# A fused attention and two-layer MoE kernel: streamed tiles placed at multiples of 64 bytes, and later attention tiles, weight splits and scalings put at other steps

## The chip, the cores and the metric

The kernel runs on one core of one Trainium2 chip. The metric is the device time of one execution in microseconds (us); the profile is of one further execution on the same core. The engines are named as in the profile: PE (TensorE's matmuls), PEld (its weight loads), DVE (VectorE), ACT (ScalarE), POOL (GpSimd), SP (the queue that issues most DMAs).

## The reference

Three layers follow one another, all in float32: a sparse attention, a gated layer and a squared-ReLU layer.

```python
scores_l = scale * q @ k^T, kept where |pos_q - pos_k| < 16        # (2, 8, 768, 768), head size 64
scores_s = scale * q @ k_sum^T + log(32)                           # 24 block maxima of k per head
a = softmax(concat(scores_l, scores_s));  x = a @ concat(v, block means of v)
x = attn_out reshaped to 1536 tokens x 512
xn = x / sqrt(mean(x*x) + 1e-6) * rms_g
x = (silu(xn @ w_gate) * (xn @ w_val)) @ w_out                     # 512 -> 1536 -> 512
h = max(x @ w_in, 0);  out = (s * h * h + b) @ w_out2              # 512 -> 2048 -> 512
```

## The kernel before

**Tokens.** The 1536 tokens are 12 tiles of 128 (tile number `tau`). Tiles 0 to 3 are the first chunk: their attention runs first, then the MLP layers run on these 512 tokens (stages 1 to 4). The attention of tiles 4 to 11 is not a stage of its own: its pieces are put between the matmuls of stages 1 to 3. When stage 4 is done, the remaining 1024 tokens go through the same two layers in a second form (`pair_product`, seven products of half-size blocks instead of eight), and then through `down_wide` and `out_wide_tile`.

**Products.** Each weight is split into a rounded high part and a low part, each activation too, and a product is three matmuls: high by high, low by high, high by low (`product`, L583 to L585). In stages 1 to 3 the weights are the stationary operand and the activations are streamed, 256 or 512 columns at a time: `x_hi`, `x_lo` in stages 1 and 3, `hid_rounded` in stage 2. In stage 4 and in `out_wide_tile` the activations are stationary and the weights `w_hi`, `w_lo` are streamed. In `pair_product` the streamed tile is `parts`; in `down_wide` it is `x_rows_rounded` (first four blocks) or `parts` (the other eight) for the high part and `hid_rounded` for the low part.

**Steps.** The order around the change is written out by hand. Stage 1 has 48 steps of two products, the first 16 on 256 columns; stage 2 has steps 48 to 71 (`QUARTERS` = 48), stage 3 steps 72 to 103 (`WIDE_AT` = 72), stage 4 begins at step 104. On every engine, a function `attention_steps(s)` is called at each step and issues the attention pieces whose turn it is; the engines are in order, so what stands behind a waiting instruction waits too. A later tile with base step `b` (list `BASES`) takes this way, with j the pair of heads (0 to 3):

- PE at `b`: `scores`. DVE at `b` to `b`+3: `mask_pair` (L1502). ACT at `b`+1 to `b`+4: `exp_pair` (L1023).
- DVE at `b`+3 (pairs 0, 1) and `b`+5 (pairs 2, 3): `invert_sums` (L1513, L1515). POOL at the same steps: `normalise` (L2053), two instructions a pair.
- PE at `b`+5 (pairs 0, 1) and `b`+7 (pairs 2, 3), one step more for tile 4: `turn_probs` (L536, three transposes a pair into the banks `turns` and `attn_out`). ACT copies the result (L1034), and PE multiplies it with the values (`pv`) as the next tile begins.
- ACT in the next tile's steps: `square_x` (L1040) and `scale_g` (L1048, four instructions). Of the last tile, the mean of squares (L568) is taken in stage 4.

**Weights.** Slot n of a ring of four is loaded by SP, then rounded by POOL (`w_high`, L2077, writes `w_hi`), then DVE takes the rest (`w_low`, L1475, writes `w_lo`; it waits for `w_hi`). SP loads slot n+4 when `w_low(n)` is done. Both are called two slots ahead of PE. POOL calls `w_high` at every third step in stage 2 and every fourth in stage 3, after `attention_steps` of that step.

**Places.** Tiles are placed one behind the other, each at a multiple of 32 bytes of its partition. In the built program the streamed tiles and their weights begin here (bytes; the remainder by 64 behind it):

| tile | before | changed |
|---|---|---|
| `w_hi`, `w_lo` | 17536 (0), 35968 (0) | the same |
| `hid_rounded`, `x_rows_rounded` | 54400 (0), 119936 (0) | the same |
| `x_hi`, `x_lo` | 144608 (32), 152800 (32) | 144640 (0), 152832 (0) |
| `parts` | 144608 (32) | 144640 (0) |
| `ident`, `pT`, `k_win` (attention) | all 32 | all 0 |

Their rows and blocks are whole multiples of 1024 or 2048 bytes, so each matmul's first byte has the remainder of its tile.

Of the kernel before, what the change touches and what calls it, by code (L numbers as in the profile page):

```python
# [11 lines left out]
P = 128  # L12
BLOCK, WINDOW = 32, 16
# [3 lines left out]
AHEAD = 2  # L17
# [5 lines left out]
def attention_moe_program(nc, q_t, k_t, v_t, v_win, w_up, w_down, w_down_pairs, g_cols, w_up2, w_down2, s2, b2, out, B, H, S, D):  # L23
# [3 lines left out]
    NB = S // BLOCK  # L27
# [22 lines left out]
    S_AT, M_AT, E_AT = 0, (0, 1, 2, 3), (1, 2, 3, 4)  # L50
    I_AT, N_AT, WINDOW_AT, T_AT = (3, 5), (3, 3, 5, 5), 8, (5, 5, 7, 7)
    PV_AT, SQ_AT, XG_AT, RED_AT = (10, 0), (10, 0), (11, 4), (11, 1)
    ONES_AT, EPS_AT, POW_AT, SPREAD_AT, XN_AT = (14, 5), (14, 5), (14, 5), (16, 7), (17, 8)

    BASES = (7, 19, 33, 45, 57, 69, 81, 93)
    K_AT = (23, 25, 26, 28)
    FIRST_FULL = ((5, 4), (14, 5))
    VSUM_AT, V_TURN_AT = (1, 3), 30

    GATE_AT, VALUE_AT = (4, 5, 6, 7), (2, 3, 0, 1)  # L60
    WT = (NT - TILES) * P
# [9 lines left out]
    with ExitStack() as ctx:  # L71
# [3 lines left out]
        def sb(name, shape, dt=F32):  # L75
            return ctx.enter_context(nc.sbuf_tensor(name, shape, dt))
# [15 lines left out]
        elem = [sb(f"elem{i}", [P, TC]) for i in range(4)]  # L92
        g_col = sb("g_col", [P, KC])
        s_col, b_col = sb("s_col", [P, 1]), sb("b_col", [P, 1])


        early = ExitStack()

        def sb_early(name, shape, dt=F32):
            return early.enter_context(nc.sbuf_tensor(name, shape, dt))  # L100
# [4 lines left out]
        k_win = [sb_early(f"k_win{i}", [P, NPAIR, SW]) for i in range(2)]  # L105
        qT = [sb_early(f"qT{i}", [P, NPAIR, P]) for i in range(3)]
        v_all = sb_early("v_all", [P, NPAIR * S])
        block_of = sb_early("block_of", [P, NB + BLOCK - 4])
        v_sums = sb_early("v_sums", [P, NPAIR, P])
        v_a = [sb_early(f"v_a{i}", [P, 2, NPAIR, D]) for i in range(2)]  # L110
        v_b = [sb_early(f"v_b{i}", [P, NPAIR, 2, D]) for i in range(2)]
        masks = sb_early("masks", [P, 3, KW])
        probs = sb_early("probs", [P, NPAIR, 2, SW])
        pT = [sb_early(f"pT{j}", [P, 3, P]) for j in range(NPAIR)]
# [117 lines left out]
        def values_at(s, steps):  # L232

            alone, joined = steps
            return [TILES + i for i, base in enumerate(BASES)
                    if s == (BASES[i + 1] + joined if TILES + i + 1 not in (PER_B, NT) else base + alone)]

# [765 lines left out]
        def _(act):  # L1003
# [15 lines left out]
            def exp_pair(tau, j):  # L1019
                act.wait_ge(masked, NPAIR * tau + j + 1)  # L1020
                for e in range(2):
                    h, p_h = 2 * j + e, probs_of(tau, j)[:, e, 0:KW]
                    last = act.activation(p_h, p_h, ACT.Exp, bias=neg_max[side(tau)][:, h:h + 1], scale=-1.0,  # L1023
                                          accum_out=row_sum[side(tau)][:, h:h + 1])
                last.then_inc(exp_done, 1)
# [17 lines left out]
            def scale_g(tau):  # L1043
                if tau == 0:
                    act.wait_ge(consts_in, 48)
                after(act, x1_lo_ready, min(tau - 1, TILES))
                for j in range(KC):
                    last = act.activation(xn(tau)[:, j, :], out_bank(tau)[:, j * P:(j + 1) * P], ACT.Copy,  # L1048
                                          scale=g_col[:, j:j + 1])
                last.then_inc(xg_ready, 1)  # L1050
# [43 lines left out]
            def attention_steps(s):  # L1094

                for tau in values_at(s, SQ_AT):
                    square_x(tau)
                for tau in values_at(s, XG_AT):
                    scale_g(tau)
                for j in range(NPAIR):  # L1100
                    for tau in turns_at(s, j):
                        copy_pT(tau, j, (PT, O)[j % 2])
                for j in range(NPAIR):
                    for tau in at_step(s, E_AT[j]):
                        exp_pair(tau, j)
                if s == V_TURN_AT + 1:
                    place_v_sums(1, 0)
                    place_v_sums(1, 1)
# [361 lines left out]
        def _(dve):  # L1470
            def w_low(n):

                if n < SLOTS:
                    dve.wait_ge(w_hi_ready, n + 1)
                    dve.tensor_tensor(lo_at(n), raw_at(n), hi_at(n).bitcast(F32), ALU.subtract).then_inc(w_lo_ready, 1)  # L1475
# [112 lines left out]
            def g_low(u):  # L1588
                dve.wait_ge(g_hi_ready, u + 1)
                dve.scalar_tensor_tensor(out=hid_lo(u, ALL), in0=elem[u % 4][:, :], scalar=b_col[:, :],  # L1590
                                         in1=hid_hi(u, ALL).bitcast(F32), op0=ALU.add, op1=ALU.subtract).then_inc(g_lo_ready, 1)
# [266 lines left out]
            h_low(PIECES[-1])  # L1858
            for s in range(QUARTERS, WIDE_AT):
                attention_steps(s)  # L1860
                if s % 3 == 0:
                    w_low(SLOT2 + (s - QUARTERS) // 3 + AHEAD)
                if s % 6 == 1 and s > QUARTERS + 1:
                    x2_low((s - QUARTERS) // 6 - 1)
            x2_low(KC - 1)
            for u in range(F2):
                attention_steps(WIDE_AT + 2 * u)
                if u % 2 == 0:
                    w_low(SLOT3 + u // 2 + AHEAD)
                if u > 0:  # L1870
                    scaled_square(u - 1)
                attention_steps(WIDE_AT + 2 * u + 1)
                if u > 1:
                    g_low(u - 2)
            scaled_square(F2 - 1)
            g_low(F2 - 2)
            g_low(F2 - 1)
# [339 lines left out]
```

## Time and profile before

| what | value |
|---|---|
| device time, median of 3 runs | 640.11 us (639.83 to 640.74) |
| the profiled execution: time, span | 638.3 us, 636.4 us |
| PE busy, share of the span | 620.1 us, 97% |
| DVE, ACT, POOL busy | 409.2, 298.8, 108.9 us |
| granted TensorE clock, mean | 0.997 |

The span is from the first to the last instruction of the program. Busy time of PE is modelled: each matmul is shown longer than the step to the next one, so the step from start to start, or the count in a stretch without waits, tells more than the busy share.

### The profile page before, as it was taken

The numbers are of one execution on the slowest core, as the hardware profiler recorded it, in microseconds if no ns is written. First come the engines' busy times: TensorE is split into PE (matmuls) and PEld (weight loads), VectorE is DVE, ScalarE is ACT, GpSimd is POOL, SyncE is SP. The second block draws the span as 40 slices with busy tenths as digits, with TensorE's granted clock in tenths as the row PEclk, the third lists the DMA queues.
The fourth block names the chain that finished last, engine by engine and source line by source line (L and its number), as shares of the span: only waits on it lengthen the run. The fifth ranks groups of instructions, "written<-read, shape, count | busy, mean of one in ns | idle before, by whom it ended". The sixth has DMA issues, their size and how long they took to land.

```text
span 636.4 us, 9128 instructions
## 1 busy us (share of the span) xinstructions
PE 620.1 (97%) x3225; PEld 501.5 (79%) x3225; DVE 409.2 (64%) x758; ACT 298.8 (47%) x618; POOL 108.9 (17%) x180
## 2 busy tenths in 40 slices
PE   9999999899998989999999999999999999899998
PEld 5799888778776767888888888888878887788886
DVE  8997777564476657757887878843388786643311
ACT  5864544423445644044354455713158778532211
POOL 6835325146225132100000000000000000000000
PEclk9999999999999989999999999999999999999999
DMA  9951632134232121222212123110202123200003
GB/s 316 292 184 38 237 88 90 47 115 148 72 105 85 37 66 67 67 99 67 65 35 67 37 96 100 33 34 0 100 2 66 34 100 99 72 29 1 0 1 132
DMA packets 25292, 52.88 MB, mean 83 GB/s; under 512 B 7584, under 2 KB 11808, under 8 KB 25248
## 3 DMA queue, kind: packets, MB, share of 16 engines
q1 hardware_dynamic: 24096, 50.21, 24.6%
q10 hardware_dynamic: 1152, 2.10, 0.9%
q8 instruction: 26, 0.43, 0.3%
q14 instruction: 18, 0.15, 0.1%
HBM read 49.16 MB, written 3.15 MB: 82 GB/s over the span
## 4 chain that ended last, share of the span: by engine, by line
PE 77%; issue 14%; POOL 6%; ACT 2%; DVE 1%; POOLq 0%; ACTq 0%
PE mlp L583 11%; PE mlp L584 10%; PE mlp L585 10%; PE scores L583 4%; PE scores L584 4%; PE scores L585 4%; POOL w_hi L2077 3%; POOL probs L2053 2%; PE mlp L821 2%; PE mlp L819 2%; PE mlp L820 2%; PE attn_out L583 1%; PE attn_out L585 1%; PE attn_out L584 1%; PE turns L536 1%
## 5 line engine op out<-in xcount | busy, mean ns | idle before, releaser
L1475 DVE TENSOR_TENSOR w_lo<-w_raw,w_hi 128x1024 fp32r<-128x1024 f32 x36 | 50.7, 1409 | 33.2 <-POOL w_hi L2077 33.2
L583 PE MATMUL mlp<-x_hi,w_hi 128*128 128x512 f32 (+1 forms) x192 | 71.7, 374 | 0.0
L585 PE MATMUL mlp<-x_hi,w_lo 128*128 128x512 f32 (+1 forms) x192 | 69.3, 361 | 0.0
L584 PE MATMUL mlp<-x_lo,w_hi 128*128 128x512 f32 (+1 forms) x192 | 69.3, 361 | 0.0
L2053 POOL TENSOR_SCALAR probs<-probs,row_inv 128x184 f32<-128x184 f32 x88 | 40.0, 473 | 110.0 <-DVE row_inv L1515 110.0
L583 PE MATMUL mlp<-parts,w_hi 128*128 128x512 f32 x132 | 52.3, 396 | 0.0
L585 PE MATMUL mlp<-parts,w_lo 128*128 128x512 f32 x132 | 52.1, 395 | 0.0
L2077 POOL TENSOR_SCALAR w_hi<-w_raw 128x1024 fp32r<-128x1024 f32 x36 | 46.3, 1291 | 20.5 <-PE attn_out L706 12.9
L1756 DVE TENSOR_TENSOR hid_rounded<-hid,x_rows_rounded 128x1024 fp32r<-128x1024 f32 x16 | 19.4, 1225 | 45.1 <-ACT x_rows_rounded L1261 45.1
L1023 ACT ACTIVATE probs<-probs,neg_max 128x184 f32<-128x184 f32 x88 | 38.5, 442 | 9.9 <-DVE neg_max L1502 9.6
L583 PEld LDWEIGHTS mlp<-x_hi,w_hi 128*128 128x128 f32 x192 | 36.6, 191 | 7.3 <-issue 1.6
L1128 ACT ACTIVATE w_hi<-w_raw 128x1280 fp32r<-128x1280 f32 x20 | 25.3, 1266 | 34.8 <-PE attn_out L706 18.4
L585 PEld LDWEIGHTS mlp<-x_hi,w_lo 128*128 128x128 f32 x192 | 36.4, 190 | 6.0
L584 PEld LDWEIGHTS mlp<-x_lo,w_hi 128*128 128x128 f32 x192 | 36.5, 190 | 5.0
L584 PE MATMUL mlp<-parts,w_hi 128*128 128x512 f32 x100 | 39.7, 397 | 0.0
L584 PE MATMUL mlp<-hid_rounded,w_hi 128*128 128x512 f32 x96 | 37.5, 391 | 0.0
L1261 ACT ACTIVATE x_rows_rounded<-hid 128x1024 fp32r<-128x1024 f32 x16 | 16.7, 1058 | 42.6 <-PE mlp L821 42.5
L1660 DVE TENSOR_TENSOR w_lo<-w_raw,w_hi 128x1280 fp32r<-128x1280 f32 x20 | 29.7, 1486 | 1.8 <-ACT w_hi L1128 1.8
L583 PEld LDWEIGHTS mlp<-parts,w_hi 128*128 128x128 f32 x132 | 24.8, 188 | 6.3 <-ACT first L1163 0.3
L585 PEld LDWEIGHTS mlp<-parts,w_lo 128*128 128x128 f32 x132 | 24.8, 188 | 6.1
L583 PE MATMUL scores<-parts,w_hi 128*128 128x512 f32 x72 | 28.5, 396 | 0.0
L585 PE MATMUL scores<-parts,w_lo 128*128 128x512 f32 x72 | 28.4, 394 | 0.0
(318 smaller groups left out, 1590.0 us busy)
## 6 DMA issues: line engine op xcount, KB each, us to landing
w_raw<-in_w_up SPq DMA_DIRECT2D x40, 512.0 KB, 3.6
w_raw<-in_w_down SPq DMA_DIRECT2D x16, 512.0 KB, 3.6
w_raw<-in_w_down SPq DMA_DIRECT2D x8, 384.0 KB, 3.0
w_raw<-in_w_down_pairs SPq DMA_DIRECT2D x6, 512.0 KB, 3.6
qT<-in_q_t SPq DMA_DIRECT2D x11, 256.0 KB, 5.1
kT<-in_k_t SPq DMA_DIRECT2D x4, 464.0 KB, 4.8
kT<-in_k_t SPq DMA_DIRECT2D x4, 400.0 KB, 5.8
v_all<-in_v_win SPq DMA_DIRECT2D x6, 256.0 KB, 6.8
```

The costliest lines, as they stand in the source:

```text
L583: pe.matmul(acc, wh, hi, start=first, stop=False, skip_group_check=onto)
L584: pe.matmul(acc, wh, lo, start=False, stop=False, skip_group_check=onto)
L585: return pe.matmul(acc, wl, hi, start=False, stop=final, skip_group_check=onto)
L819: pe.matmul(acc, gw_hi(kt)[:, toks], wh, start=(kt == 0), stop=False)
L1023: last = act.activation(p_h, p_h, ACT.Exp, bias=neg_max[side(tau)][:, h:h + 1], scale=-1.0, accum_out=row_sum[side(tau)][:, h:h + 1])
L1128: act.activation(a_at(w_hi, q), pair_raw(q)[:, 3:8, :, :].rearrange("p b k n -> p (b k) n"), ACT.Copy).then_inc(a_hi_ready, 1)
L1261: act.activation(gw_hi(kt), hid[:, kt, :], ACT.Copy).then_inc(gw_hi_ready, 1)
L1475: dve.tensor_tensor(lo_at(n), raw_at(n), hi_at(n).bitcast(F32), ALU.subtract).then_inc(w_lo_ready, 1)
L1660: dve.tensor_tensor(a_at(w_lo, q), pair_raw(q)[:, 3:8, :, :].rearrange("p b k n -> p (b k) n"), a_at(w_hi, q).bitcast(F32), ALU.subtract). ...
L1756: dve.tensor_tensor(hid_r[:, kt, :], hid[:, kt, :], gw_hi(kt).bitcast(F32), ALU.subtract).then_inc(gw_lo_ready, 1)
L2053: last = pool.tensor_scalar(p_h, p_h, row_inv[side(tau)][:, h:h + 1], 0.0, ALU.mult, ALU.add)
L2077: pool.tensor_scalar(hi_at(n), raw_at(n), 1.0, 0.0, ALU.mult, ALU.add).then_inc(w_hi_ready, 1)
```

## The change

A tile `to_line` of 32 bytes, which nothing uses, is put ahead of the early tiles, and `block_of` (208 bytes) is moved behind `v_b`. The bases of tiles 4 to 8 become 3, 2, 2, 1 and 1 steps earlier, with the block maxima and sums of the second batch (`K_AT`, `V_TURN_AT`) two steps earlier. The last tile's mean of squares and scaling come one step later. On ACT, `scale_g` stands behind the exponentials of its step. On DVE, `w_low` stands two steps later in stage 2, and in stage 3 at the end of odd units instead of the middle of even ones.

```diff
-    ONES_AT, EPS_AT, POW_AT, SPREAD_AT, XN_AT = (14, 5), (14, 5), (14, 5), (16, 7), (17, 8)
+    ONES_AT, EPS_AT, POW_AT, SPREAD_AT, XN_AT = (15, 5), (15, 5), (15, 5), (17, 7), (18, 8)
...
-    BASES = (7, 19, 33, 45, 57, 69, 81, 93)
-    K_AT = (23, 25, 26, 28)
+    BASES = (4, 17, 31, 44, 56, 69, 81, 93)
+    K_AT = (21, 23, 24, 26)
...
-    VSUM_AT, V_TURN_AT = (1, 3), 30
+    VSUM_AT, V_TURN_AT = (1, 3), 28
...
         s_col, b_col = sb("s_col", [P, 1]), sb("b_col", [P, 1])
+        to_line = sb("to_line", [P, 8])
...
-                for tau in values_at(s, XG_AT):
-                    scale_g(tau)
                 for j in range(NPAIR):
                     for tau in turns_at(s, j):
                         copy_pT(tau, j, (PT, O)[j % 2])
                 for j in range(NPAIR):
                     for tau in at_step(s, E_AT[j]):
                         exp_pair(tau, j)
+                for tau in values_at(s, XG_AT):
+                    scale_g(tau)
...
             for s in range(QUARTERS, WIDE_AT):
                 attention_steps(s)
-                if s % 3 == 0:
+                if s % 3 == 2:
                     w_low(SLOT2 + (s - QUARTERS) // 3 + AHEAD)
...
                 attention_steps(WIDE_AT + 2 * u)
-                if u % 2 == 0:
-                    w_low(SLOT3 + u // 2 + AHEAD)
                 if u > 0:
                     scaled_square(u - 1)
                 attention_steps(WIDE_AT + 2 * u + 1)
                 if u > 1:
                     g_low(u - 2)
+                if u % 2 == 1:
+                    w_low(SLOT3 + u // 2 + AHEAD)
```

The changed program has one line more, so its line numbers are higher by one from there on. On DVE, in the first 16 steps, this is the place of tile 4 before; the two L1502 rows with `probs` are one pair's mask:

```order
L1561 SCALAR_TENSOR_TENSOR elem<-elem,mlp 128x256
L1493 COPY v_sums<-v_sums 128x4x24
L1569 SCALAR_TENSOR_TENSOR elem<-elem,mlp 128x256
L1475 TENSOR_TENSOR w_lo<-w_raw,w_hi 128x1024
L1575 TENSOR_TENSOR hid_rounded<-elem,hid_rounded 128x256
L1502 ISA probs,neg_max<-scores,masks 128x184
L1502 ISA neg_max 128x1
```

And this is the same place in the changed program:

```order
L1562 SCALAR_TENSOR_TENSOR elem<-elem,mlp 128x256
L1503 ISA probs,neg_max<-scores,masks 128x184
L1503 ISA neg_max 128x1
L1503 ISA probs,neg_max<-scores,masks 128x184
L1503 ISA neg_max 128x1
L1494 COPY v_sums<-v_sums 128x4x24
L1570 SCALAR_TENSOR_TENSOR elem<-elem,mlp 128x256
L1503 ISA probs,neg_max<-scores,masks 128x184
L1503 ISA neg_max 128x1
L1503 ISA probs,neg_max<-scores,masks 128x184
L1503 ISA neg_max 128x1
L1476 TENSOR_TENSOR w_lo<-w_raw,w_hi 128x1024
```

The copy of the sums, a gated multiplication and the split of slot 4, which stood ahead of tile 4's masks, now stand among them.

On DVE, in stage 3, this is tile 11 before, from `invert_sums` of pairs 0, 1 to that of pairs 2, 3 (tile 10 reads alike):

```order
L1513 TENSOR_SCALAR row_inv<-row_sum 128x4
L1515 RECIPROCAL row_inv<-row_inv 128x4
L1475 TENSOR_TENSOR w_lo<-w_raw,w_hi 128x1024
L1586 SCALAR_TENSOR_TENSOR elem<-elem,s_col 128x512
L1590 SCALAR_TENSOR_TENSOR hid_rounded<-elem,b_col,hid_rounded 128x512
L1513 TENSOR_SCALAR row_inv<-row_sum 128x4
L1515 RECIPROCAL row_inv<-row_inv 128x4
```

And this is the same stretch in the changed program:

```order
L1514 TENSOR_SCALAR row_inv<-row_sum 128x4
L1516 RECIPROCAL row_inv<-row_inv 128x4
L1587 SCALAR_TENSOR_TENSOR elem<-elem,s_col 128x512
L1591 SCALAR_TENSOR_TENSOR hid_rounded<-elem,b_col,hid_rounded 128x512
L1514 TENSOR_SCALAR row_inv<-row_sum 128x4
L1516 RECIPROCAL row_inv<-row_inv 128x4
```

The split of the weights no longer stands between the two inversions; it comes after the second one.

On ACT, in the same steps of tile 11, before (the two rows of L1023 are pairs 2 and 3):

```order
L1023 ACTIVATE probs,row_sum<-probs,neg_max 128x184 x2
L1076 ACTIVATE elem<-mlp 128x512
L1048 ACTIVATE x_rows<-mlp,g_col 128x128 x4
L1023 ACTIVATE probs,row_sum<-probs,neg_max 128x184 x2
L1080 ACTIVATE hid_rounded<-elem,b_col 128x512
```

And in the changed program:

```order
L1024 ACTIVATE probs,row_sum<-probs,neg_max 128x184 x2
L1077 ACTIVATE elem<-mlp 128x512
L1024 ACTIVATE probs,row_sum<-probs,neg_max 128x184 x2
L1049 ACTIVATE x_rows<-mlp,g_col 128x128 x4
L1081 ACTIVATE hid_rounded<-elem,b_col 128x512
```

The four scalings have changed places with the exponentials of pair 3.

## Rows read from the trace of the kernel before

**Rows 1.** Busy time of the engines, share of the span, instructions (the page).

```profile
PE 620.1 (97%) x3225; PEld 501.5 (79%) x3225; DVE 409.2 (64%) x758; ACT 298.8 (47%) x618; POOL 108.9 (17%) x180
```

**Rows 2.** Waits of PE: for whom, us in total, times, longest us.

```profile
PE turns L536 <- POOL probs L2053: 6.1, 4, 2.2
PE attn_out L536 <- POOL probs L2053: 2.6, 8, 0.7
PE attn_out L583 <- ACT fourth L1181: 1.6, 1, 1.6
...
PE mlp L568 <- DVE sq_sum L1537: 0.7, 1, 0.7
```

**Rows 3.** Stretches: us, busy of PE, PEld, DVE, ACT, POOL, granted clock, DMA.

```profile
42.00:51.00 9.00, 9.00 (x76) 9.00 (x76) 7.88 (x19) 2.88 (x8) 2.65 (x3) 1.00 0.36 112
...
219.00:230.00 11.00, 8.28 (x36) 6.18 (x36) 6.68 (x10) 5.40 (x13) 6.68 (x10) 0.86 0.16 48
281.00:391.00 110.00, 110.00 (x473) 88.51 (x472) 85.86 (x129) 54.05 (x81) 0.00 (x0) 1.00 0.21 68
548.00:628.00 80.00, 80.00 (x354) 66.20 (x353) 24.36 (x23) 22.19 (x25) 0.00 (x0) 1.00 0.07 23
```

**Rows 4.** PE's matmuls by form, 402 to 443 us (`down_wide`): count, busy us, mean ns.

```profile
L583 PE MATMUL mlp<-parts,w_hi 128*128 128x512 f32 x24 | 9.5, 395 | 0.0
...
L583 PE MATMUL mlp<-x_rows_rounded,w_hi 128*128 128x512 f32 x13 | 5.1, 389 | 0.0
```

**Rows 5.** PE's matmuls by form, 105 to 112 us (stage 1).

```profile
L584 PE MATMUL mlp<-x_lo,w_hi 128*128 128x512 f32 x9 | 3.5, 394 | 0.0
```

**Rows 6.** PE in order of time, tile 11: start, us, instruction, count, idle before.

```profile
225.44 0.52 PE L536 MATMUL turns<-ident,probs 128*128 128x128 f32 x3 [2.17 <-POOL probs L2053]
...
227.12 0.63 PE L584 MATMUL mlp<-x_lo,w_hi 128*128 128x512 f32 x1
227.55 0.63 PE L585 MATMUL mlp<-x_hi,w_lo 128*128 128x512 f32 x1
```

**Rows 7.** DVE in order of time, tile 11.

```profile
217.68 0.18 DVE L1515 RECIPROCAL row_inv<-row_inv 128x4 f32<-128x4 f32 x1
220.62 1.22 DVE L1475 TENSOR_TENSOR w_lo<-w_raw,w_hi 128x1024 fp32r<-128x1024 f32 x1 [2.77 <-POOL w_hi L2077]
...
223.29 0.18 DVE L1515 RECIPROCAL row_inv<-row_inv 128x4 f32<-128x4 f32 x1
```

**Rows 8.** POOL in order of time, tile 11.

```profile
217.95 1.62 POOL L2053 TENSOR_SCALAR probs<-probs,row_inv 128x184 f32<-128x184 f32 x4 [13.08 <-DVE row_inv L1515]
219.54 1.05 POOL L2077 TENSOR_SCALAR w_hi<-w_raw 128x1024 fp32r<-128x1024 f32 x1
223.56 2.53 POOL L2053 TENSOR_SCALAR probs<-probs,row_inv 128x184 f32<-128x184 f32 x4 [2.97 <-DVE row_inv L1515]
```

**Rows 9.** ACT in order of time, tile 11.

```profile
217.75 1.13 ACT L1048 ACTIVATE x_rows<-mlp,g_col 128x128 f32<-128x128 f32 x4
```

**Rows 10.** PE in order of time, tile 7's first turn.

```profile
124.74 0.52 PE L536 MATMUL turns<-ident,probs 128*128 128x128 f32 x3 [1.32 <-POOL probs L2053]
```

**Rows 11.** DVE in order of time, end of stage 1.

```profile
120.76 0.69 DVE L1569 SCALAR_TENSOR_TENSOR elem<-elem,mlp 128x512 f32<-128x512 f32 x1 [1.27 <-PE mlp L585]
```

**Rows 12.** PE in order of time, tile 9: its first turn, and pair 3's.

```profile
169.91 0.52 PE L536 MATMUL turns<-ident,probs 128*128 128x128 f32 x3 [0.44 <-POOL probs L2053]
...
175.40 0.52 PE L536 MATMUL attn_out<-ident,probs 128*128 128x128 f32 x3 [0.70 <-POOL probs L2053]
```

**Rows 13.** DVE in order of time, tile 4: two gated multiplications.

```profile
52.93 0.42 DVE L1561 SCALAR_TENSOR_TENSOR elem<-elem,mlp 128x256 f32<-128x256 f32 x1
...
53.98 0.42 DVE L1569 SCALAR_TENSOR_TENSOR elem<-elem,mlp 128x256 f32<-128x256 f32 x1
```

**Rows 14.** POOL in order of time, tile 4.

```profile
55.87 1.70 POOL L2053 TENSOR_SCALAR probs<-probs,row_inv 128x184 f32<-128x184 f32 x4 [5.36 <-DVE row_inv L1515]
```

**Rows 15.** PE in order of time, tile 4's first turn.

```profile
57.32 0.49 PE L536 MATMUL turns<-ident,probs 128*128 128x128 f32 x3
```

More of the change, by code:

```diff
@@ L107, in attention_moe_program @@
         v_all = sb_early("v_all", [P, NPAIR * S])
-        block_of = sb_early("block_of", [P, NB + BLOCK - 4])
         v_sums = sb_early("v_sums", [P, NPAIR, P])
@@ L111, in attention_moe_program @@
         v_b = [sb_early(f"v_b{i}", [P, NPAIR, 2, D]) for i in range(2)]
+        block_of = sb_early("block_of", [P, NB + BLOCK - 4])
         masks = sb_early("masks", [P, 3, KW])
```

## The prediction, made before the changed kernel was run

> **What bounds the kernel now.** The page's busy shares come first: PE is busy for 97% of the span, DVE for 64% [rows 1]. So the time is the sum of PE's steps and of PE's waits, and both parts of the change have to be priced on PE. The list of PE's waits comes next, to see what lies between its steps. `turn_probs` waits 6.1 + 2.6 us in twelve waits for POOL's `normalise`, and one wait of 0.7 us is for the last tile's sum of squares [rows 2]. Then the stretches, to see what a step costs: from 281 to 391 us 473 matmuls of 512 columns fill 110 us without a pause, 232.6 ns each; from 548 to 628 us 354 of them fill 80 us, 226.0 ns each, at the same granted clock of 1.00 [rows 3]. The first stretch streams `parts`, the second `w_hi` and `w_lo`. The view by forms says that this is the streamed tile's doing: within one stretch, with the same weights and the same output tile, a matmul that streams `parts` is shown for 395 ns and one that streams `x_rows_rounded` for 389 [rows 4]. `parts` begins at 32 beyond a multiple of 64 bytes, the other three tiles at a multiple.
>
> **The change, part by part.**
>
> *Streamed tiles.* `parts`, `x_hi` and `x_lo` get the remainder 0. The program streams `parts` in 968 matmuls of 512 columns (264 + 264 + 200 with the one pair of weight tiles, three times 80 with the other). At 6.6 ns each (232.6 − 226.0) that is 6.4 us. `x_hi` and `x_lo` are streamed by 384 matmuls of 512 columns; `x_lo`'s are shown for 394 ns against 389 [rows 5, 4], so 5 ns, 1.9 us. The 192 of 256 columns I put at half, 3 ns, 0.6 us. Together 8.9 us. I take off 0.4 us, because two waits for ACT's `fourth`, one of them 1.6 us [rows 2], end when ACT has done its work, which no alignment of PE's operands shortens. **−8.5 us.** From below the bound is nothing, should `parts` be slow for another reason than its place (its values, say). From above: the attention's float32 matmuls (some 700) read `ident`, `pT` and `k_win`, which move too; the trace has no aligned twin of them, so up to 700 × 6.6 ns = 4.6 us more; I take nothing, since no row shows such a cost.
>
> A page speaks against this part. The Trainium skill ("SBUF — State Buffer", section "Specifications (TRN2)") gives the memory's line as 16 bytes, and a start at 32 beyond a multiple of 64 is already at the start of such a line. By it the change of place would save nothing and the sum would be the schedule's alone; the 389 against 395 ns [rows 4] are what no line of 16 bytes explains.
>
> *What a wait costs.* Beside its idle time a wait loses the overlap of two matmuls: one is shown for 389 ns but steps on after about 226 [rows 3, 4], so 0.16 us.
>
> *Tiles 10 and 11.* In tile 11 PE idles 2.17 us ahead of pair 2's turn [rows 6]. The turn waits for `normalise` of pairs 2 and 3, which POOL begins at 223.56 [rows 8], which follows `invert_sums` on DVE at 223.29 [rows 7]. DVE was late because `w_low` stood ahead of it and waited 2.77 us for `w_hi` [rows 7]; POOL began that `w_hi` at 219.54, behind the four `normalise` of pairs 0 and 1 [rows 8]. In the changed order `w_low` stands behind both inversions, so the 2.77 us and its own 1.22 us leave the path. What is late next is ACT: pair 3's sums come from its exponentials, which `scale_g` (1.13 us, [rows 9]) no longer precedes, and `g_low` on DVE, which waits for ACT. I put the inversion at about 221.5, 1.8 us earlier. POOL then takes 1.62 to 2.53 us for its four [rows 8]. The turn therefore is ready 1.8 us earlier, and of 2.17 + 0.16 about half a microsecond stays; tile 10's wait is the same (6.1 − 1.32 − 0.44 − 2.17 = 2.17, [rows 2, 10, 12, 6]). **−3.6 us** for both; bounds nothing (the wait for ACT takes the place of the one for POOL) and −4.7.
>
> *The clock behind tile 11's wait.* From 219 to 230 us the granted clock is 0.86 [rows 3], and behind the wait matmuls step by 0.43 us (227.12 to 227.55, [rows 6]) in place of 0.23: PE idled, and then ran at the lower of its two levels, 1.2 GHz, for a while. 0.14 × 11 us is 1.5 us; with its edges I take **−1.6 us**, if the shorter wait does not lower it again. Tile 10's wait was as long and lowered nothing, so the bounds are 0 and −1.75.
>
> *Tile 7.* Its first turn waits 1.32 us [rows 10]. At the end of stage 1 the last piece's gated multiplication waited 1.27 us for PE on DVE [rows 11], with tile 7's masks behind it. With base 44 the masks and pair 0's inversion fall ahead of that piece. The wait goes, with its pair's 0.28 and a later 0.27 (two of the eight short ones of [rows 2]) and three overlaps: **−2.3 us**; bounds 0 and −2.3.
>
> *Tile 9.* Its base stays. The first turn's 0.44 us is the stage border's and stays; pair 3's wait of 0.70 us [rows 12] goes, as slot 22's `w_low` leaves its place ahead of the inversion: **−0.9 us**.
>
> *Last tile.* Its mean of squares waits 0.7 us for DVE's sum [rows 2] and comes a step later, but a `w_low` now stands ahead of that sum: **−0.25 us**, between 0 and −0.9.
>
> *Tile 4, a new wait.* Its base moves by three steps of six matmuls; 76 of them take 9 us [rows 3], so 18 take 2.1 us and PE reaches the first turn at 57.32 − 2.1 = 55.2 [rows 15]. DVE is busy 7.88 of the 9 us ahead [rows 3], so the masks come no sooner for being asked sooner: all that moves from ahead of the inversion to behind it are two gated multiplications of at most 0.42 us [rows 13], 0.8 us. POOL's first pair was ready at 55.87 + 1.70/2 = 56.7 [rows 14], so now at 55.9. PE waits 0.7 us, then about 0.3 for the second pair, and loses two overlaps: **+1.4 us**; bounds 0.3 and 2.6 (2.1 plus the second pair's).
>
> *The rest.* `K_AT`, `V_TURN_AT` and the loads that SP issues earlier for tiles 5 to 9 fall under stretches in which PE waits for nothing; tiles 5, 6 and 8 show no wait before. Slots are still split some four steps of 1.4 us ahead of PE; were this cover gone, each late split would cost PE what [rows 7] shows for DVE, up to 2.8 us. I put it at nothing.
>
> *Sum.* −8.5 − 3.6 − 1.6 − 2.3 − 0.9 − 0.25 + 1.4 = −15.75 us. The profiled execution took 638.3 us and would take 622.5; the median of the runs shown is 640.11, 0.3% above it, and gives **624.4 us**.
>
> **The rivals.**
>
> A. *Place costs nothing.* `parts` is slower for another cause. The schedule alone then gives −7.25, about 632.9 us. The rows against it are the twins of [rows 4] and the two stretches of [rows 3]; for it speaks only that values and place changed together in both. The Trainium skill ("SBUF — State Buffer", section "Specifications (TRN2)") would have it so. Chance 0.12.
>
> B. *The waits move.* Tile 4's queue on DVE costs 2.6, tiles 10 and 11 keep half (−1.8), and the clock stays low behind tile 11 as before. The schedule then gives −1.8 − 2.3 − 0.9 + 2.6 = −2.4, in all −10.9, and with some of tile 7's wait kept too some −11.5 to −9.5: about 629 us. For it: DVE's 7.88 of 9 us [rows 3] and POOL's 2.53 us [rows 8]. Chance 0.13; A and B together, about 637.5 us, 0.02.
>
> C. *Slower: the new place streams worse.* The 1352 matmuls of 512 columns on the moved tiles could step slower at 144640 than at 144608, if what slows them is not the remainder but their neighbourhood. Against the schedule's −7.25 it decides once each loses more than 5.4 ns (7.25 us / 1352); at 6.6 ns the sum is −7.25 + 8.9 = +1.65, about 642 us. Only that the tiles at remainder 0 are all the quick ones [rows 4] speaks against it. Chance 0.02.
>
> **How the numbers follow.** The likeliest case, with 0.71, has its own range from 620 (the upper bounds of tiles 10 and 11, and part of the attention's 4.6 us) to 627.5 (the clock and tile 4 at their dear ends). To leave out no more than 2 in 10 the range reaches through B: 619.5 to 631.0. A change within 0.2% (1.3 us) can't be told from none here; only a mix of A and B ends there. So faster 0.97, the same 0.01, slower 0.02.
>
> **What would show it.** Step for step: matmuls of `parts` shown for 389 ns, and 473 of them between 281 and 391 us taking 107 (right), or still 395 and 110 (A). No wait of `turn_probs` above 1 us; a granted clock of 1.00 around tile 11; DVE's `w_low` never ahead of an inversion that PE waits for. A wait of 1 us at tile 4's first turn near 55 us that was not there; if it is 2 us or more, DVE's order was read wrongly. Stage 1 ends about when it did (1.4 us lost at tile 4, some 1.5 gained by `x_hi` and `x_lo`), stage 3 about 9 us earlier. The prediction is wrong if `parts` stays at 395 ns, or if `normalise` in tiles 10 and 11 still begins more than 5 us after that of their first pairs.

## The result

The changed kernel takes 633.1 us (median of 4 runs, 632.66 to 633.38) against 640.4 us of the kernel before: a ratio of 0.9893, 95% interval 0.9873 to 0.9912. The forecast was 624.4 us, range 619.5 to 631.0. So it is faster, by about 1.1%, but 8.7 us slower than forecast: about half of the 15.75 us came.

The stretches of the changed kernel (us; busy of PE, PEld, DVE, ACT, POOL; granted clock; DMA), for those of [rows 3]:

```profile
42.00:51.00 9.00, 9.00 (x81) 8.87 (x82) 7.75 (x19) 3.24 (x9) 2.37 (x3) 1.00 0.46 148
194.00:205.00 11.00, 10.90 (x46) 8.57 (x47) 8.02 (x12) 5.32 (x11) 8.09 (x9) 0.84 0.13 49
219.00:230.00 11.00, 9.17 (x45) 6.98 (x45) 7.25 (x11) 5.63 (x12) 7.91 (x10) 1.00 0.19 74
281.00:391.00 110.00, 110.00 (x477) 89.33 (x476) 87.91 (x132) 55.05 (x83) 0.00 (x0) 1.00 0.19 63
548.00:628.00 80.00, 80.00 (x354) 66.28 (x353) 23.26 (x22) 19.09 (x20) 0.00 (x0) 1.00 0.10 33
```

Two readings decide the matter. From 281 to 391 us 477 matmuls are done where 473 were: a step of 230.6 ns, not the 226 forecast (that would be 487). And the stretch of low granted clock has not gone, it has moved: 0.84 at 194 to 205 us, behind tile 10, while tile 11's stretch is now at 1.00. The matmuls by form at 402 to 443 us say the first again, for [rows 4]:

```profile
L584 PE MATMUL mlp<-parts,w_hi 128*128 128x512 f32 x26 | 10.2, 393 | 0.0
...
L584 PE MATMUL mlp<-x_rows_rounded,w_hi 128*128 128x512 f32 x10 | 3.9, 390 | 0.0
```

Each row names the streamed tile and its weights behind `mlp<-`, and gives the count, the busy time and the mean length in ns. The twins have come closer (393 against 390, before 395 against 389), but `parts`, now at a multiple of 64 bytes, is still not as quick as the other.

PE's waits (us in total, times, longest), for [rows 2]:

```profile
PE turns L537 <- POOL probs L2054: 4.8, 5, 1.4
PE attn_out L537 <- POOL probs L2054: 1.8, 6, 0.5
PE attn_out L584 <- ACT fourth L1182: 1.7, 1, 1.7
PE scores L519 <- issue: 1.1, 1, 1.1
...
PE mlp L569 <- issue: 0.2, 1, 0.2
```

`turn_probs` waits 6.6 us where it waited 8.7. PE in order of time shows which waits these are (start, us, idle before in brackets):

```profile
56.52 0.52 PE L537 MATMUL turns<-ident,probs 128*128 128x128 f32 x3 [0.47 <-POOL probs L2054]
57.58 0.52 PE L537 MATMUL attn_out<-ident,probs 128*128 128x128 f32 x3 [0.54 <-POOL probs L2054]
...
123.48 0.49 PE L537 MATMUL turns<-ident,probs 128*128 128x128 f32 x3
...
169.26 0.52 PE L537 MATMUL turns<-ident,probs 128*128 128x128 f32 x3 [0.45 <-POOL probs L2054]
...
173.73 0.49 PE L537 MATMUL attn_out<-ident,probs 128*128 128x128 f32 x3
...
193.18 0.52 PE L537 MATMUL turns<-ident,probs 128*128 128x128 f32 x3 [1.37 <-POOL probs L2054]
...
196.07 0.63 PE L586 MATMUL mlp<-x_hi,w_lo 128*128 128x512 f32 x1
196.50 0.63 PE L584 MATMUL mlp<-x_hi,w_hi 128*128 128x512 f32 x1
...
198.90 0.49 PE L537 MATMUL turns<-ident,probs 128*128 128x128 f32 x3
...
219.10 0.52 PE L537 MATMUL turns<-ident,probs 128*128 128x128 f32 x3 [1.36 <-POOL probs L2054]
...
224.63 0.52 PE L537 MATMUL turns<-ident,probs 128*128 128x128 f32 x3 [1.19 <-POOL probs L2054]
```

Tile 4's new wait (0.47 and 0.54 us at 56 and 57 us), tile 7's first turn without a wait (123.48, [rows 10]) and tile 9's two turns (the first still waits, pair 3 no longer, [rows 12]) are as forecast. Tiles 10 and 11 are not: their first turns, which did not wait for long before, now wait 1.37 and 1.36 us, and tile 11's second turn still waits 1.19 us. The matmul steps of 0.43 us behind tile 10 (196.07 to 196.50) are the lower level of the clock, 1.2 GHz.

Why the first turns wait is seen on DVE, tile 11, for [rows 7]:

```profile
215.59 1.22 DVE L1476 TENSOR_TENSOR w_lo<-w_raw,w_hi 128x1024 fp32r<-128x1024 f32 x1
216.72 0.34 DVE L1503 CUSTOM_DVE_ANT_0 probs<-turns,masks 128x184 f32<-128x184 f32 x1
...
217.46 0.18 DVE L1516 RECIPROCAL row_inv<-row_inv 128x4 f32<-128x4 f32 x1
...
220.01 1.29 DVE L1591 SCALAR_TENSOR_TENSOR hid_rounded<-elem,b_col,hid_rounded 128x512 fp32r<-128x512 f32 x1 [1.74 <-ACT hid_rounded L1081]
...
221.41 0.18 DVE L1516 RECIPROCAL row_inv<-row_inv 128x4 f32<-128x4 f32 x1
```

`w_low` has left its place between the two inversions, and now stands, for 1.22 us, between the masks of the tile: what follows it, the masks of pair 3 and the first inversion, comes that much later. The second inversion (221.41) now comes 3.95 us behind the first (217.46), before 5.61 us (217.68 and 223.29, [rows 7]): that is 1.7 us sooner, near the 1.8 of the prediction. POOL's part, for [rows 8]:

```profile
217.74 2.01 POOL L2054 TENSOR_SCALAR probs<-probs,row_inv 128x184 f32<-128x184 f32 x4 [14.72 <-DVE row_inv L1516]
...
221.69 3.58 POOL L2054 TENSOR_SCALAR probs<-probs,row_inv 128x184 f32<-128x184 f32 x4 [0.93 <-DVE row_inv L1516]
```

The four `normalise` of pairs 2 and 3 take 3.58 us, where the prediction allowed 1.62 to 2.53.

### The profile page after: what moved, and what is told of

Its sections match the earlier page's. It is cut to its first block, busy times and chain, and to the rows that moved or that the text cites. A ratio compares the mean times of both kernels' runs of the same rounds, so it can differ in the third digit from the quotient of the medians.

```text
span 631.6 us, 9127 instructions
## 1 busy us (share of the span) xinstructions
PE 616.6 (98%) x3225; PEld 502.0 (79%) x3225; DVE 407.8 (65%) x758; ACT 299.1 (47%) x618; POOL 107.0 (17%) x180
## 4 chain that ended last, share of the span: by engine, by line
PE 79%; issue 11%; POOL 5%; ACT 2%; DVE 1%; DMA 1%; SPq 0%; POOLq 0%; ACTq 0%; DVEq 0%
PE mlp L584 11%; PE mlp L586 11%; PE mlp L585 11%; PE scores L584 4%; PE scores L586 4%; PE scores L585 4%; POOL probs L2054 3%; PE mlp L820 2%; PE mlp L821 2%; PE mlp L822 2%; POOL w_hi L2078 2%; PE attn_out L584 1%; PE attn_out L586 1%; PE attn_out L585 1%; PE turns L537 1%
## 5 line engine op out<-in xcount | busy, mean ns | idle before, releaser
L2054 POOL TENSOR_SCALAR probs<-probs,row_inv 128x184 f32<-128x184 f32 x88 | 44.3, 519 | 99.9 <-DVE row_inv L1516 99.9
L1476 DVE TENSOR_TENSOR w_lo<-w_raw,w_hi 128x1024 fp32r<-128x1024 f32 x36 | 47.8, 1328 | 2.6 <-POOL w_hi L2078 2.6
L2078 POOL TENSOR_SCALAR w_hi<-w_raw 128x1024 fp32r<-128x1024 f32 x36 | 41.2, 1146 | 29.1 <-PE mlp L586 17.4
```

Of the source, the lines that this page charges most:

```text
L2054: last = pool.tensor_scalar(p_h, p_h, row_inv[side(tau)][:, h:h + 1], 0.0, ALU.mult, ALU.add)
L2078: pool.tensor_scalar(hi_at(n), raw_at(n), 1.0, 0.0, ALU.mult, ALU.add).then_inc(w_hi_ready, 1)
```

## The experiments

**The two parts of the change, one by one.** The kernel before with the new places:

```diff
+        to_line = sb("to_line", [P, 8])
...
-        block_of = sb_early("block_of", [P, NB + BLOCK - 4])
         v_sums = sb_early("v_sums", [P, NPAIR, P])
...
+        block_of = sb_early("block_of", [P, NB + BLOCK - 4])
```

> The kernel before with the change of places alone (the tile of 32 bytes and the move of block_of). Prediction's theory (remainder 0 is worth 6.6 ns per streamed matmul): parts at 226 to 227 ns a step, 8.5 us off, about 631.9 us. Theory after the result (the remainder by 64 is the smaller part of what parts loses): steps of parts 231 to 232 ns, some 477 matmuls in the 110 us of the seven-product form, 2 to 3 us off, about 637.5 us. Rival (place does nothing, the 1.7 ns seen come from the moved work): 640.4 us.

Measured: 638.16 us against 639.7, ratio 0.9978 (0.9965 to 0.9990): 1.5 us off, with 0.6 to 2.2 in the interval. Its stretch from 281 to 391 us:

```profile
281.00:391.00 110.00, 110.00 (x476) 89.32 (x476) 85.75 (x129) 53.73 (x81) 0.00 (x0) 1.00 0.23 72
```

476 matmuls, against 477 in the changed kernel. So this place gives about 1.5 ns a matmul and not 6.6.

The changed kernel with the old places (the diff above taken back):

> The changed kernel with the old places, so the new steps alone. Prediction's sum for the steps: 7.25 us off, about 633.1 us. Theory after the result: tiles 7 and 9 give 3.2 us, the last tile 0.3, tile 4 takes 1.4, and tiles 10 and 11 together give about 0.5 to 2 (their waits have moved to the first turns), so 3 to 5 us off, 635.5 to 637.5 us. Place and steps together should add up to the 7.3 us of the whole change.

Measured: 635.18 us, ratio 0.9933 (0.9921 to 0.9946): 4.5 us off (3.5 to 5.1). The two parts add up to 6.0 us; the whole change gave 7.3, within the three intervals.

**Where the streamed tiles begin.** The tiles that were quick all along begin at 54400, 119936, 17536 and 35968 bytes. All of these are at 128 beyond a multiple of 256, and so are the weights `w_hi` and `w_lo` that are loaded beside them. The changed kernel's `parts` (144640) is at 0. Four runs moved this remainder by the size of the filling tile, first with 416 bytes:

```diff
-        to_line = sb("to_line", [P, 8])
+        to_line = sb("to_line", [P, 104])
```

> The changed kernel with a filling tile of 416 in place of 32 bytes, so that parts, x_hi and x_lo begin at 128 beyond a multiple of 512 bytes, as the quick tiles (hid_rounded, x_rows_rounded, w_hi, w_lo) do. Theory: the place modulo 512, next to that of the weights, sets the step; parts goes to 227 ns in the 281 to 391 us stretch, (231.6 - 227) x 968 + (232.5 - 227) x 384 = 6.5 us off, about 626.5 us. Rival: beyond 64 bytes the place is nothing and parts is slow for another reason; 633.1 us, 231 to 232 ns.

Measured: 627.76 us, ratio 0.9822 (0.9806 to 0.9837), some 4.5 us below the changed kernel by the ratios. Its stretch:

```profile
281.00:391.00 110.00, 110.00 (x487) 90.92 (x486) 90.24 (x135) 56.08 (x84) 0.00 (x0) 1.00 0.21 67
```

487 matmuls in 110 us is 225.9 ns: `parts` is now as quick as any. With `[P, 40]`, 160 bytes:

> The changed kernel with a filling tile of 160 in place of 32 bytes: parts, x_hi and x_lo begin at 384 beyond a multiple of 512, weights stay at 128. If the remainder by 256 counts: 227 ns and some 627.8 us. If that by 512 counts: parts stays at 230 to 233 ns, some 633 us.

Measured: 627.63 us, ratio 0.9818 (0.9795 to 0.9841). Its stretches, and its matmuls by form at 402 to 443 us:

```profile
194.00:205.00 11.00, 9.49 (x45) 7.38 (x44) 7.99 (x12) 4.49 (x8) 7.24 (x8) 1.00 0.13 49
219.00:230.00 11.00, 9.49 (x63) 7.33 (x64) 6.95 (x11) 4.06 (x8) 6.25 (x8) 1.00 0.15 48
281.00:391.00 110.00, 110.00 (x487) 90.96 (x486) 90.21 (x135) 56.10 (x84) 0.00 (x0) 1.00 0.20 67
```

```profile
L584 PE MATMUL mlp<-parts,w_hi 128*128 128x512 f32 x26 | 10.1, 389 | 0.0
L584 PE MATMUL mlp<-x_rows_rounded,w_hi 128*128 128x512 f32 x4 | 1.6, 389 | 0.0
```

The twins are equal at last, 389 and 389. What counts here is the remainder by 256; that by 512 adds nothing. (Both gains fall short of the 6.5 us worked out beforehand. PE's waits for `normalise` are 6.5 + 2.1 us here against 4.8 + 1.8 in the profiled execution of the changed kernel. Of these 2.0 us, 1.5 are at the second turns of tile 10, which waited for nothing there because PE came to them at the lower clock; the first turns of tiles 10 and 11 wait 0.15 us longer each.) With `[P, 24]`, 96 bytes (in the expectation this is called 192 beyond a multiple of 256; the tile in fact begins at 144704, 64 beyond one, and the distance of 64 to the weights' 128 is as stated):

> The changed kernel with a filling tile of 96 in place of 32 bytes: parts, x_hi and x_lo begin at 192 beyond a multiple of 256, 64 away from the weights' 128, still at a multiple of 64. If only the weights' own remainder by 256 is quick: steps of 229 to 234 ns and some 633 us, as at 0 of 256 in the changed kernel. If any place but 128 away is quick: 227 ns, 627.6 us. If the cost falls with the distance to the weights' remainder: between the two, some 630 us.

Measured: 634.58 us, ratio 0.9931 (0.9903 to 0.9959). Its stretch:

```profile
281.00:391.00 110.00, 110.00 (x474) 88.76 (x473) 87.60 (x131) 54.96 (x82) 0.00 (x0) 1.00 0.19 63
```

474 matmuls, 232.1 ns: at a multiple of 64, and as slow as the kernel before. It is not the remainder by 64 that counts, nor the nearness.

Is 128 itself the quick remainder, or is it the weights' remainder? One run moved the weights and every streamed tile to 0 beyond a multiple of 256:

```diff
+        shift = sb("shift", [P, 32])
         w_hi = sb("w_hi", [P, ENTRY[-1] + 8, P], F32R)
...
-        to_line = sb("to_line", [P, 8])
+        to_line = sb("to_line", [P, 104])
```

> The changed kernel with one filling tile of 128 bytes ahead of w_hi and one of 416 in place of 32 ahead of x_hi: all weights and all streamed tiles begin at 256 beyond a multiple of 512. Theory R (what counts is that streamed tile and weights begin at the same remainder by 512): parts 226 to 227 ns as in the run with 128 for all, w_hi streamed in the last stage 226 as ever; about 627.8 us. Rival A (the remainder 128 itself is the quick one): every stage goes to some 231 to 232 ns, the quick ones too (some 880 matmuls by 5 ns, 4.4 us), about 637.5 us.

Measured: 627.67 us, ratio 0.9818 (0.9795 to 0.9840). Its stretch:

```profile
281.00:391.00 110.00, 110.00 (x487) 90.92 (x486) 90.20 (x135) 56.07 (x84) 0.00 (x0) 1.00 0.20 67
```

At the same remainder 0 at which `parts` was slow in the changed kernel, it is quick, with the weights at 0 too. That run's rival falls: with weights at 128 the quick place is 128, and with weights at 0 it is 0. The run moved every tile that lies between them by the same 128 bytes. That it is the weights that count, and not another tile in use at the time, is the likeliest reading, but is not shown by itself. The last run of this kind took the kernel before, moved nothing but the places, and put them right (160 bytes):

> The kernel before with the change of places alone, as in e1_place_only, but with a filling tile of 160 in place of 32 bytes, so that parts, x_hi and x_lo stand at 128 beyond a multiple of 256, as the weights do. Theory (the prediction's 6.6 and 5 ns a matmul were right in size and hang on the remainder by 256 against the weights, not on that by 64): 8.0 to 9.5 us off the kernel before, against the 1.5 us of e1_place_only. Rival (part of the gain seen in the changed kernel at this place comes through its steps): 5 to 7 us off.

Measured: 631.73 us against 639.5, ratio 0.9886 (0.9870 to 0.9903): 7.8 us off by the medians, 6.2 to 8.3 by the interval; it lies between the two expectations and its interval reaches into both. Its stretch has 486 matmuls:

```profile
281.00:391.00 110.00, 110.00 (x486) 90.94 (x485) 88.01 (x132) 56.61 (x85) 0.00 (x0) 1.00 0.20 67
```

So the size of the prediction's term (8.5 us) was about right. It hung on another remainder.

The traces also hold a case against the simplest form of the rule. The second pair of weight tiles, `w_hi_b` and `w_lo_b`, lies 57344 bytes behind `parts`, a multiple of 256, so it always has the remainder of `parts`. In the kernel before both are at 224, in the run with 96 bytes at 64, in the changed kernel at 0, in the run with 160 bytes at 128. These are the matmuls of `w_hi_b` with the low part of the activations, whose neighbours in the order use the same pair. One row is from each of the four kernels: before (224), with 96 bytes (64), changed (0) and with 160 bytes (128).

```profile
L584 PE MATMUL mlp<-parts,w_hi_b 128*128 128x512 f32 x48 | 19.0, 397 | 0.0
...
L585 PE MATMUL mlp<-parts,w_hi_b 128*128 128x512 f32 x48 | 18.9, 393 | 0.0
...
L585 PE MATMUL mlp<-parts,w_hi_b 128*128 128x512 f32 x48 | 18.7, 390 | 0.0
...
L585 PE MATMUL mlp<-parts,w_hi_b 128*128 128x512 f32 x48 | 18.7, 389 | 0.0
```

Equal remainders are quick at 0 and at 128, and slow at 64 and at 224. So an equal remainder is not enough at every place. Both quick ones are multiples of 128; whether that is the second condition, no run tried.

**The split between the masks.** The changed kernel with stage 3's `w_low` back in the middle of even units:

```diff
                 attention_steps(WIDE_AT + 2 * u)
+                if u % 2 == 0:
+                    w_low(SLOT3 + u // 2 + AHEAD)
...
-                if u % 2 == 1:
-                    w_low(SLOT3 + u // 2 + AHEAD)
```

> The changed kernel with stage 3's weight split at its old place on DVE (middle of even units), scaling still later. Theory: the split between two masks is what makes the first turns of tiles 10 and 11 wait 1.4 us each; back in its place these waits go and the second turns' 2.17 us come back; in sum 0.4 us slower to 1 us quicker than the changed kernel. Prediction's theory (the split at the end of odd units takes 1.8 us off each tile): 3.6 us slower than the changed kernel, 636.7 us. Rival: the first turns wait for something else (scaling, or PE being there sooner) and stay at 1.4 us.

Measured: 635.2 us, ratio 0.9927 (0.9913 to 0.9942), some 2 us slower than the changed kernel. Tile 10's turns, PE in order of time:

```profile
192.19 0.52 PE L537 MATMUL turns<-ident,probs 128*128 128x128 f32 x3
...
198.71 0.52 PE L537 MATMUL turns<-ident,probs 128*128 128x128 f32 x3 [2.18 <-POOL probs L2054]
```

The first turn's wait has gone and the second's 2.18 us is back, so the split's place does set both. The time fits neither sum: the expectation left out that slot 22's `w_low` goes back too, and with it pair 3's wait at tile 9 (0.7 us idle). The move of the split is thus worth about 2 us, not 3.6 + 0.9. Part of that is the clock: the two executions at a mean granted clock of 0.997 took 633.83 and 634.15 us, the three at 0.994 took 635.2 to 635.43.

Then the splits kept clear of both masks and inversions, with POOL's rounding two steps earlier where that asks for it:

```diff
+    SPLIT_AT = (75, 79, 80, 87, 91, 92, 99, 103)
+    ROUND_AT = (72, 76, 78, 84, 88, 90, 96, 100)
...
+                if WIDE_AT + 2 * u in SPLIT_AT:
+                    w_low(SLOT3 + SPLIT_AT.index(WIDE_AT + 2 * u) + AHEAD)
...
-                if s % 4 == 0:
-                    w_high(slot_at(s) + AHEAD)
+                if s in ROUND_AT:
+                    w_high(SLOT3 + ROUND_AT.index(s) + AHEAD)
```

> The changed kernel with stage 3's weight splits kept out of the tiles' masks and inversions: DVE splits after steps 75, 79, 80, 87, 91, 92, 99, 103, POOL rounds at 72, 76, 78, 84, 88, 90, 96, 100. Theory (the split between the masks sets the first turns' wait): the two first-turn waits of 1.4 us go, tile 11's second of 1.2 us shrinks to under 0.5, and with it the stretch at a granted clock below 1; 3 to 5 us off the changed kernel, 628 to 630 us. Rival (scaling on ACT and the gated products on DVE are as late as the split was): waits of over 1 us stay, less than 1.5 us off.

Measured: 630.93 us, ratio 0.9868 (0.9845 to 0.9891): 1.6 us below the changed kernel by the ratios, 2.2 by the medians, less than expected. Tile 11's turns on PE, and DVE ahead of the second:

```profile
217.34 0.52 PE L539 MATMUL turns<-ident,probs 128*128 128x128 f32 x3 [0.37 <-POOL probs L2058]
...
222.85 0.52 PE L539 MATMUL turns<-ident,probs 128*128 128x128 f32 x3 [1.19 <-POOL probs L2058]
```

```profile
218.24 1.29 DVE L1593 SCALAR_TENSOR_TENSOR hid_rounded<-elem,b_col,hid_rounded 128x512 fp32r<-128x512 f32 x1 [1.74 <-ACT hid_rounded L1083]
...
219.65 0.18 DVE L1518 RECIPROCAL row_inv<-row_inv 128x4 f32<-128x4 f32 x1
```

The first turn's 1.36 us is down to 0.37. The second's stays: its inversion stands behind a gated product that waits 1.74 us for ACT, and takes 1.29 us itself. So both theories held in part, one for each turn.

**The second turns.** With the right place (160 bytes), the clear splits, and DVE's second inversion one step earlier, ahead of that product:

```diff
-    I_AT, N_AT, WINDOW_AT, T_AT = (3, 5), (3, 3, 5, 5), 8, (5, 5, 7, 7)
+    I_AT, N_AT, WINDOW_AT, T_AT = (3, 4), (3, 3, 5, 5), 8, (5, 5, 7, 7)
```

> The run with the place at 384 of 512, with stage 3's splits kept clear of the tiles as in split_clear, and the inversion for pairs 2 and 3 one step earlier on DVE (4 instead of 5 steps after the base), so ahead of the gated product that waits 1.74 us for ACT. Theory (the second turns of tiles 10 and 11 wait for that inversion, behind the gated product, and it in turn behind scaling on ACT): second turns' 1.2 us go or fall under 0.5, first turns' fall to 0.5; 3.5 to 5 us off the 627.6 us of the place alone, 623 to 624 us. Rival (the inversion itself waits as long for the last exponential on ACT, and holds the masks and products behind it): less than 1 us below split_clear's gain of 1.5, some 625.5 to 626 us.

Measured: 624.3 us, ratio 0.9764 (0.9742 to 0.9786), 3.3 us below the run with 160 bytes, just short of the expected 3.5. PE in order of time at tile 11, then POOL, then DVE's second inversion:

```profile
218.87 0.49 PE L539 MATMUL turns<-ident,probs 128*128 128x128 f32 x3
220.57 0.52 PE L539 MATMUL attn_out<-ident,probs 128*128 128x128 f32 x3 [1.21 <-POOL probs L2058]
```

```profile
213.23 2.16 POOL L2058 TENSOR_SCALAR probs<-probs,row_inv 128x184 f32<-128x184 f32 x4 [13.45 <-DVE row_inv L1518]
215.37 1.04 POOL L2082 TENSOR_SCALAR w_hi<-w_raw 128x1024 fp32r<-128x1024 f32 x1
216.39 4.03 POOL L2058 TENSOR_SCALAR probs<-probs,row_inv 128x184 f32<-128x184 f32 x4
```

```profile
214.26 0.18 DVE L1518 RECIPROCAL row_inv<-row_inv 128x4 f32<-128x4 f32 x1
```

Pair 2's turn no longer waits. Pair 3's now does, 1.21 us: POOL begins the four `normalise` at once after its rounding, but takes 4.03 us for them. The inversion had been done since 214.44, so of what is left 1.04 us is the rounding that stands ahead of them on POOL, and the rest their own time. The same with tile 4's base a step later:

```diff
-    BASES = (4, 17, 31, 44, 56, 69, 81, 93)
+    BASES = (5, 17, 31, 44, 56, 69, 81, 93)
```

> As invert_early, with tile 4's base at step 5 in place of 4. Theory (tile 4's wait of 0.63 + 0.73 us at its first turns is DVE being full ahead of it): PE comes one step of 0.7 us later, the waits fall to 0.4 us together, 0.9 us below invert_early. Rival (what waits is moved with the base, DVE having one more instruction ahead): no change within 0.3 us.

Measured: 624.52 us, ratio 0.9765 (0.9743 to 0.9787): no change. The rival held: tile 4's two waits are 0.33 + 0.44 us, where they were 0.45 + 0.28 with the earlier base.

**Later turns.** The changed kernel with PE's turns a step later:

```diff
-    I_AT, N_AT, WINDOW_AT, T_AT = (3, 5), (3, 3, 5, 5), 8, (5, 5, 7, 7)
+    I_AT, N_AT, WINDOW_AT, T_AT = (3, 5), (3, 3, 5, 5), 8, (6, 6, 8, 8)
```

> The changed kernel with every later tile's turns one step later on PE (6 and 8 steps after the base, tile 4 one more) and nothing else. Theory (the probabilities come up to 1.4 us late, and nothing behind the turns is due soon): the waits at tiles 4, 9, 10, 11 (1.4 + 1.1 + 2.3 + 3.8 us) go but for the short ones between two turns of a pair; 4 to 6 us off the changed kernel. Rival: PE waits in the next place (the copies that ACT makes, or the product with the values), and the time stays within 1 us.

Measured: 639.06 us, ratio 0.9999 (0.9986 to 1.0013): the whole gain lost, worse than either theory. PE's waits, and POOL at tile 10:

```profile
PE scores L573 <- POOL rstd L2060: 10.5, 4, 4.5
```

```profile
195.33 4.00 POOL L2054 TENSOR_SCALAR probs<-probs,row_inv 128x184 f32<-128x184 f32 x4 [0.93 <-DVE row_inv L1516]
199.30 0.54 POOL L2060 TENSOR_TENSOR rstd<-mean_eps,minus_half 128x1 f32<-128x1 f32 x1
```

The waits for `normalise` are gone, but PE now meets `spread_rstd` of the tile before, which used to stand behind the second turns, ahead of them. It waits up to 4.5 us for POOL's `rstd`, which stands behind the same four `normalise`. From 194 to 205 us, the stretch of the longest of these waits, the granted clock is 0.70, so the loss is not the waits alone. The place in the order that waits was not the one that was named.

## Why the prediction was wrong, point by point

**Streamed tiles: the step that failed first, by 7 us.** "`parts` begins at 32 beyond a multiple of 64 bytes, the other three tiles at a multiple" was true, and was not the cause. The quick tiles share something else: the remainder by 256 of the weights, 128. Moving by 32 bytes to the wrong remainder gave 1.5 us (0.6 to 2.2) in place of 8.5; the right one gave 7.8 us on the same kernel. The size, 6.6 ns by 968, was sound: 473 matmuls became 486 or 487 in 110 us. Rival A ("place costs nothing") came nearest in its time, 632.9 us, but by luck: the right place is worth 7.8 us, the one tried gave 1.5, and the steps gave 4.5 us (run with the old places) in place of rival A's 7.25.

The Trainium skill ("SBUF — State Buffer", section "Specifications (TRN2)") was cited against this term. Its line of 16 bytes explains neither the slow nor the quick places, which differ by 64 and more. Another page of the Trainium skill ("TensorE: Matmul & The Clock Gate", section "Step-by-step: what each phase is for") gives TensorE one read port for the streamed operand and one for the weights, so that loading takes nothing from streaming; by it the weights' place would not matter. The run with all tiles at 0 by 256 points the other way: `parts` is at 0 there as in the changed kernel, and 487 matmuls fit where 477 did.

**Tiles 4, 7, 9 and the last tile: right.** Tile 4: forecast 1.4 us, measured 0.47 + 0.54 us of idle, 1.3 with the 0.16 us that the prediction adds to each wait (no run measured this 0.16 by itself). All came later than forecast, PE at 56.05 in place of 55.2 us, because of a wait of 1.1 us near the start (`scores`, "issue") that was 0.3 before. Tile 7's turn no longer waits; of its three waits one of 0.2 us is left. Tile 9's first wait stayed (0.45 us) and pair 3's went. The last tile's 0.7 us is 0.2.

**Tiles 10 and 11: wrong, 3 us.** "The 2.77 us and its own 1.22 us leave the path" held for the second turn alone. The `w_low` that left the place between the inversions went into a place between the masks, and the prediction left this out: it compared the stretch that the split left, not the one it came to. The idle of both tiles' turns fell from 2 x 2.7 to 1.6 + 3.1 us, so by 0.7 in place of 3.6. Even that came with the low clock: in the run with 160 bytes, where the clock stays at 1.00, each of the two tiles idles 3.3 us. In the run with the old places the low stretch is at tile 11, which idles 1.6 us, and tile 10, at full clock, idles 3.1. Added to it, "POOL then takes 1.62 to 2.53 us" was mis-sized: 3.58 us here, up to 4.03 in the runs, while DVE runs gated products and the split. The Trainium skill ("GPSIMD Engine Reference", section "1. Specifications") says that GpSimd's interfaces to SBUF are shared with VectorE and contended by its instructions with two SBUF inputs; the trace agrees, 1.62 us with DVE idle [rows 7, 8] against 4.03 with DVE at work, and the gated product itself goes from 0.75 to 1.29 us beside POOL's work.

**The clock: wrong, 1.6 us in the profiled execution.** The low stretch has moved to the first wait of tile 10. That it need not follow such a wait is seen in the run with 160 bytes: waits of 1.51 us at the first turns of tiles 10 and 11, and 1.00 in both stretches. The other three executions of the changed kernel had a mean granted clock of 0.999 to 1.000, against 0.997 in the profiled one, and yet were only 0.1 to 0.7 us quicker. So the term can't be added to that of the waits: the low clock hid the wait of tile 10's second turn (198.90 above), which is back at full clock. Tile 10's second turn in the run with 160 bytes:

```profile
197.18 0.52 PE L537 MATMUL turns<-ident,probs 128*128 128x128 f32 x3 [1.24 <-POOL probs L2054]
```

What makes the clock fall in one execution and not in another stays open.

**What the trace sums leave.** The misses add up to 7 + 3 + 1.6 = 11.6 us, and 12.4 with the 0.8 us lost near the start; the median missed by 8.7. The sum was made on the profiled execution, and there it missed by 11.0: a span of 636.4 - 15.75 = 620.6 us was forecast, 631.6 came. The medians differ by 7.3 us where the spans differ by 4.8, as the profiled execution of before was one of its quicker ones. In the later runs the kernel before took 637.95 to 639.16 us at a mean granted clock of 0.997, as in the profiled execution, and 639.21 to 641.94 at 0.992 to 0.995: the clock goes with most of this, though no trace shows those executions. The 1.4 us between 12.4 and 11.0 is not traced.

Of the shares, 0.71 stood on the case that failed. A and B together stood at 0.02 with 637.5 us; what came is close to them in kind, with the steps (4.5 us) better than in B (2.4 us).

## What to carry to other kernels

When a set of quick and a set of slow tiles differ by a remainder, work out the remainders by 32, 64, 128, 256 and 512, of the partner operand too, before naming one: here the table gave only that by 64. For an instruction that is moved on an in-order engine, read the place that it comes to as closely as the one that it leaves. A small filling tile makes such a place a thing to be tried in one run: the right one, with splits clear of the masks and an earlier inversion, ends at 624.3 us, 1.3% below the changed kernel by the ratios.

## What was not expected of the hardware

A matmul of 512 columns steps by 225.9 ns where its streamed tile begins at the weights' remainder by 256 bytes (128 and 128, or 0 and 0), and by 230.6 to 232.6 ns at distances of 64, 96 and 128 from it. An equal remainder of 64 or 224 did not help (393 and 397 ns shown, 389 where quick). Nor is it told by one matmul alone: in the changed kernel the products with `w_hi_b` and `w_lo_b` have tile and weights both at 0 by 256, yet most are shown for 388 to 394 ns, in turn with products whose weights are at 128. That the load of the next weights beside the streaming is what collides would fit this last case, but was only argued, and it does not explain the slow 64 and 224. The cause stays open.
